# The first layer's logits from three bfloat16 parts, and number and weight stored apart from z

### Which function is being tuned?

```python
def _moe2_ref(x, w_gate, w_output_gate, w1, w2):
    N, D = x.shape
    E = w_gate.shape[1]
    logits = x @ w_gate
    e_idx = np.argmax(logits, axis=1)
    logits_s = logits - logits.max(-1, keepdims=True)
    probs = np.exp(logits_s)
    probs /= probs.sum(-1, keepdims=True) + 1e-09
    gate_w = probs[np.arange(N), e_idx]
    eom = 1.0 / (1.0 + np.exp(-(x @ w_output_gate)))
    out = np.zeros((N, D), dtype=np.float32)
    for e in range(E):
        mask = e_idx == e
        ...
        h = np.maximum(x[mask] @ w1[e], 0.0)
        ye = h @ w2[e]
        out[mask] = gate_w[mask, None] * eom[mask, e, None] * ye
    return out.astype(np.float32)
```

### What was edited?

The gate's weight is split once into three bfloat16 parts. Each block's transposed z is split into three as well: ScalarE copies part 0 out of PSUM, VectorE subtracts it from z, ScalarE copies part 1 from the rest, VectorE writes part 2 as what is left. The parts and the rest lie in the buffers of the scan's inputs. The logits are twelve bfloat16 matmuls (part 0 against three weight parts, part 1 against two, part 2 against one, for each half and each 128 tokens), and the sum over the three column groups is taken by VectorE when it reads them. The logits move from behind hidden chunk 3 to behind chunk 6, and the choice and the weight behind chunk 7; the places go between the two halves of `down`, and their arithmetic behind the next block's x_lo. z is stored as soon as it is out of PSUM; number and weight go to the same rows in a second transfer.

```diff
...
         wg2 = sb("wg2", [P, DH, 2 * E])
+        wg2_bf = sb("wg2_bf", [P, DH, 3, 2 * E], BF16)
         live = sb("live", [P, NB + NS1])
...
         flags_a = f_in[:].rearrange("p a t d -> p (a t d)")
+        z_rest = flags_v[:, 0:NB * D]
+        z_p2 = flags_v[:, NB * D:NB * D + NB * D // 2].bitcast(BF16)
+        z_p0 = flags_a[:, 0:NB * D // 2].bitcast(BF16)
+        z_p1 = flags_a[:, NB * D // 2:NB * D].bitcast(BF16)
         sig_flat = sig[:].rearrange("p a h w -> p (a h w)")
...
         h_lo = sb("h_lo", [P, FC, NB * P], F32R)
-        z = sb("z", [P, NB, D + PAY])
-        zT = sb("zT", [P, NB, DH, P])
+        z = sb("z", [P, NB, D])
+        z_pay = sb("z_pay", [P, NB, PAY])
         lg = sb("lg", [P, NB, 2 * E])
...
+                apart(pool, m1["zev"], g1 * NB + NB)
+                at = known(g1 * (NB * P) - NB * P, 0, (NS1 - NB) * P)
+                pool.dma_start(z_rows[bass.ds(at, NB * P), 0:D].rearrange("(t p) d -> p t d", p=P),
+                               z[:]).then_inc(m1["store"], 16)
+            def pay_z(g1):
                 apart(pool, m1["pay"], g1)
-                pool.dma_start(z_rows[bass.ds(known(g1 * (NB * P) - NB * P, 0, (NS1 - NB) * P), NB * P), :].rearrange("(t p) d -> p t d", p=P),
-                               z[:]).then_inc(m1["store"], 16)
+                at = known(g1 * (NB * P) - NB * P, 0, (NS1 - NB) * P)
+                pool.dma_start(z_rows[bass.ds(at, NB * P), D:D + PAY].rearrange("(t p) d -> p t d", p=P),
+                               z_pay[:]).then_inc(m1["paid"], 16)
...
                 with pool.If(g > 0):
+                    pay_z(g)
                     list_z(g)
+                    apart(pool, m1["paid"], g * 16)
                     apart(pool, m1["listed"], g * (16 * NB))
...
+            def z_part0(g1):
+                act.wait_ge(m1["zt"], g1)
+                nc.scalar.copy(z_p0, zt_ps[:, 0:NB * D]).then_inc(m1["zp0"], 1)
+            def z_part1(g1):
+                act.wait_ge(m1["zrest"], g1)
+                nc.scalar.copy(z_p1, z_rest).then_inc(m1["zp1"], 1)
             def z_out(g1):
                 for s in range(NB):
                     act.wait_ge(m1["z"], g1 * NB + (s + 1))
-                    nc.scalar.copy(z[:, s, 0:D], z_ps[s][:, 0:D]).then_inc(m1["zev"], 1)
+                    nc.scalar.copy(z[:, s, :], z_ps[s][:, 0:D]).then_inc(m1["zev"], 1)
...
                     z_out(g)
-                hidden(m1, g, range(0, 6))
+                hidden(m1, g, range(0, 2))
+                with act.If(g > 0):
+                    z_part0(g)
+                hidden(m1, g, range(2, 4))
+                with act.If(g > 0):
+                    z_part1(g)
+                hidden(m1, g, range(4, 6))
                 split()
-                hidden(m1, g, range(6, 7))
+                hidden(m1, g, range(6, FC))
                 with act.If(g > 0):
                     exps(g)
-                hidden(m1, g, range(7, FC))
...
                 pe.wait_ge(m1["zev"], g1 * NB + NB)
+                apart(pe, m1["step"], g1 * MS + (MS - 5))
                 for s in range(NB):
...
                     for h in range(DH):
-                        last = nc.tensor.matmul(g_ps[:, s * 2 * E:(s + 1) * 2 * E], zT[:, s, h, :], wg2[:, h, :],
-                                                start=(h == 0), stop=(h == DH - 1))
+                        o = (s * DH + h) * P
+                        for n, part in enumerate((z_p0, z_p1, z_p2)):
+                            c = (3 - n) * 2 * E
+                            last = nc.tensor.matmul(g_ps[:, s * 6 * E:s * 6 * E + c], part[:, o:o + P],
+                                                    wg2_bf[:, h, 0:3 - n, :].rearrange("p c k -> p (c k)"),
+                                                    start=(h == 0 and n == 0), stop=(h == DH - 1 and n == 2),
+                                                    skip_group_check=True)
                 last.then_inc(m1["lg"], 1)
...
                     turn_z(g)
-                hidden(m1, g, ws, range(2, 4))
+                hidden(m1, g, ws, range(2, 7))
                 with pe.If(g > 0):
                     logits_z(g)
-                hidden(m1, g, ws, range(4, 7))
+                hidden(m1, g, ws, range(7, FC))
+                turn_rows(m1, g + 1)
+                down(m1, g, ws, [(0, 0)])
                 with pe.If(g > 0):
                     places_z(g)
-                hidden(m1, g, ws, range(7, FC))
-                turn_rows(m1, g + 1)
-                down(m1, g, ws)
+                down(m1, g, ws, [(1, 1)])
...
             one(v.tensor_scalar(one_lb[:], lb[:], -1.0, 1.0, ALU.mult, ALU.add)).wait()
+            for c in range(3):
+                one(v.tensor_copy(wg2_bf[:, :, c, :], wg2[:])).wait()
+                if c < 2:
+                    one(v.tensor_tensor(wg2[:], wg2[:], wg2_bf[:, :, c, :], ALU.subtract)).wait()
...
-            def z_turned(g1):
-                dve.wait_ge(m1["zt"], g1)
-                v.tensor_copy(zT[:], zt_ps[:, 0:NB * D]).then_inc(m1["ztev"], 1)
-            MS = 17
+            def z_first(g1):
+                dve.wait_ge(m1["zp0"], g1)
+                v.tensor_tensor(z_rest, zt_ps[:, 0:NB * D], z_p0, ALU.subtract).then_inc(m1["zrest"], 1)
+            def z_second(g1):
+                dve.wait_ge(m1["zp1"], g1)
+                v.tensor_tensor(z_p2, z_rest, z_p1, ALU.subtract).then_inc(m1["ztev"], 1)
             def expert1(g1):
-                st = Steps(m1["step"], g1 * MS)
+                st = Steps(m1["step"], g1 * MS + MS)
                 gate = lg[:, :, 0:E]
                 def wide(t):
                     return t[:, :, None].to_broadcast([P, NB, E])
                 dve.wait_ge(m1["lg"], g1)
-                v.tensor_copy(lg[:], g_ps[:, 0:NB * 2 * E]).then_inc(m1["lgev"], 1)
+                v.tensor_reduce(lg[:], g_ps[:, 0:NB * 6 * E].rearrange("p (s c k) -> p s k c", s=NB, c=3), AX_X,
+                                ALU.add).then_inc(m1["lgev"], 1)
                 dve.wait_ge(m1["lgev"], g1)
...
                                 negate=True).then_inc(m1["expi"], 1)
-                st(v.tensor_copy(z[:].bitcast(U32)[:, :, D:D + 1],
+                apart(dve, s_listed, g1)
+                st(v.tensor_copy(z_pay[:].bitcast(U32)[:, :, 0:1],
                                  inv1[:, bass.ds(g1 * NB, NB)].rearrange("p (a b) -> p a b", b=1)))
                 assert st.n == MS - 9
             def weight1(g1):
-                st = Steps(m1["step"], g1 * MS)
+                st = Steps(m1["step"], g1 * MS + MS)
                 st.n = MS - 9
...
                                           op1=ALU.mult)).wait()
-                v.reciprocal(z[:, :, D + 1:D + 2].rearrange("p a b -> p (a b)"), den[:]).then_inc(m1["pay"], 1)
+                v.reciprocal(z_pay[:, :, 1:2].rearrange("p a b -> p (a b)"), den[:]).then_inc(m1["pay"], 1)
                 assert st.n == MS - 6
             def place1(g1):
-                st = Steps(m1["step"], g1 * MS)
+                st = Steps(m1["step"], g1 * MS + MS)
                 st.n = MS - 6
...
                 with dve.If(g > 0):
-                    z_turned(g)
-                hidden(m1, g, range(2, 4))
+                    z_first(g)
+                hidden(m1, g, range(2, 5))
+                with dve.If(g > 0):
+                    z_second(g)
+                hidden(m1, g, range(5, FC))
                 with dve.If(g > 0):
                     expert1(g)
-                hidden(m1, g, range(4, 7))
-                with dve.If(g > 0):
                     weight1(g)
-                hidden(m1, g, range(7, FC))
+                turned(m1, g + 1)
                 with dve.If(g > 0):
                     place1(g)
-                turned(m1, g + 1)
                 split()
-            one(v.memset(z[:, :, D + 2:D + PAY], 0.0))
-            dve.sem_inc(m1["step"], MS)
+            one(v.memset(z_pay[:, :, 2:PAY], 0.0))
+            dve.sem_inc(m1["step"], 2 * MS)
             for m in (m1, m2):
                 dve.sem_inc(m["hev"], HB)
             turned(m1, 0)
             moe_loops(dve, 1, first, piece=low_part)
-            z_turned(BLOCKS1)
+            z_first(BLOCKS1)
+            z_second(BLOCKS1)
             expert1(BLOCKS1)
             weight1(BLOCKS1)
             place1(BLOCKS1)
-            dve.wait_ge(m1["step"], MS * (BLOCKS1 + 1))
+            dve.wait_ge(m1["step"], MS * (BLOCKS1 + 2))
             one(v.scalar_tensor_tensor(out=cnt_f[:], in0=rank0[:], scalar=-float(P), in1=next_rank[:], op0=ALU.mult,
...
```

More of the change, by code:

```diff
@@ L347, in moe_sems @@
                      "zt",
+                     "zp0",
+                     "zrest",
+                     "zp1",
                      "ztev",
@@ L361, in moe_sems @@
                      "place",
-                     "listed"]
+                     "listed",
+                     "paid"]
             return {n: sem(f"m{m}_{n}") for n in names}
@@ L460, in _ @@
```

(5 more changed lines are left out.)

### Where does the old version spend its time?

One profiled execution on the slowest core, in us unless ns is written; L12 is line 12 of the kernel. 1 busy time (PEld: TensorE's weight loads), 2 busy tenths in 40 slices (PEclk: granted clock), 3 DMA queues, 4 the chain that ended last, 5 costly groups with the idle time before them and its releaser, 6 DMA issues.

```text
span 1362.1 us, 34797 instructions
## 1 busy us (share of the span) xinstructions
PE 1218.7 (89%) x10168; PEld 1197.2 (88%) x10169; DVE 807.2 (59%) x2523; ACT 556.5 (41%) x1378; POOL 424.0 (31%) x511
## 2 busy tenths in 40 slices
PE   6986453789999999999999995999999999999996
PEld 6885343779999999999999984999999999999996
DVE  7997777947666666676666754443534455443332
ACT  3443222025335434453454432544544555444442
POOL 1002000013443434334334342333334334343333
PEclk9996666569999999999999996999999999999998
DMA  8994100001312223121313141331311331311111
GB/s 250 294 293 155 62 0 0 0 24 39 101 45 94 78 69 100 43 97 47 101 39 108 31 108 48 103 109 43 102 47 44 104 103 40 104 47 42 45 47 40
DMA packets 72452, 110.50 MB, mean 81 GB/s; under 512 B 10446, under 2 KB 57297, under 8 KB 72434
## 3 DMA queue, kind: packets, MB, share of 16 engines
q1 hardware_dynamic: 43090, 54.82, 12.1%
q0 software_dynamic: 18624, 44.60, 11.1%
q10 hardware_dynamic: 10720, 10.88, 2.5%
HBM read 78.34 MB, written 33.37 MB: 82 GB/s over the span
## 4 chain that ended last, share of the span: by engine, by line
PE 76%; DVE 10%; issue 7%; DMA 4%; POOL 1%; ACT 1%; DVEq 1%; POOLq 0%; ACTq 0%; SPq 0%
PE wide L957 30%; PE bank L945 25%; PE wide_a L945 8%; PE bank L936 3%; PE bank L922 3%; PE wide_a L974 2%; DVE state L1102 2%; DMA rows<-z_rows,idx 2%; DVE feed L1089 2%; DVE x_in L1149 1%; PE wide_a L967 1%; DMA z_rows<-z 1%; DVE worse_bf L1142 1%; DVE best L1141 1%; DMA rows<-y_rows,idx 1%
## 5 line engine op out<-in xcount | busy, mean ns | idle before, releaser
L1378 DVE SCALAR_TENSOR_TENSOR h_lo<-bank,h_hi 128x256 fp32r<-128x256 f32 x510 | 207.1, 423 | 380.8 <-ACT h_hi L707 370.4
L957 PE MATMUL wide<-w_hi,h_hi 128*128 128x256 f32 x1304 | 369.1, 283 | 0.0
L957 PE MATMUL wide<-w_lo,h_hi 128*128 128x256 f32 x1304 | 361.8, 277 | 0.0
L957 PE MATMUL wide<-w_hi,h_lo 128*128 128x256 f32 x1304 | 361.7, 277 | 0.0
L945 PE MATMUL bank<-x_hi,w_hi 128*128 128x256 f32 x1020 | 293.0, 287 | 10.8 <-issue 7.4
L945 PE MATMUL bank<-x_hi,w_lo 128*128 128x256 f32 x1020 | 285.4, 280 | 0.0
L945 PE MATMUL bank<-x_lo,w_hi 128*128 128x256 f32 x1020 | 285.2, 280 | 0.0
L707 ACT ACTIVATE h_hi<-bank 128x256 fp32r<-128x256 f32 x510 | 190.5, 384 | 201.5 <-PE bank L945 182.2
L957 PEld LDWEIGHTS wide<-w_hi,h_lo 128*128 128x128 f32 x1304 | 245.7, 188 | 0.0
L957 PEld LDWEIGHTS wide<-w_lo,h_hi 128*128 128x128 f32 x1304 | 245.4, 188 | 0.0
L957 PEld LDWEIGHTS wide<-w_hi,h_hi 128*128 128x128 f32 x1304 | 245.1, 188 | 0.1
(11 more groups left out here) (222 smaller groups left out, 1953.9 us busy)
## 6 DMA issues: line engine op xcount, KB each, us to landing
w_raw<-in_moe_w_dram SPq DMA_DIRECT2D x32, 1024.0 KB, 7.7
z_rows<-z POOLq DMA_DIRECT2D x40, 260.0 KB, 2.9
f_in<-in_f_logit_dram SPq DMA_DIRECT2D x19, 512.0 KB, 5.5
x_in<-in_x_dram SPq DMA_DIRECT2D x19, 512.0 KB, 6.1
y_rows<-y_tok ACTq DMA_DIRECT2D x19, 512.0 KB, 3.9
rows<-z_rows,idx POOLq DMA_INDIRECT x92
out_dram<-o_rows,token_id POOLq DMA_INDIRECT x90, 2.5
rows<-y_rows,idx POOLq DMA_INDIRECT x82
```

The source lines that it names most:

```text
L957: last = nc.tensor.matmul(z_ps[s][:, 0:D], hs[:, k, s * P:(s + 1) * P], w2_of(w, ws, k), start=(k == 0 and n == 0), stop=(k == FC - 1 and ...
L1378: v.scalar_tensor_tensor(out=h_lo[:, k, :], in0=h_ps[k % HB][:, 0:NB * P], scalar=0.0, in1=h_hi[:, k, :].bitcast(F32), op0=ALU.max, op1=AL ...
```

### How fast was the old version?

| quantity | value |
|---|---|
| time, median of 3 runs | 1364.18 us (1363.79 to 1364.72) |
| profiled execution, its span | 1363.67 us, 1362.1 us |
| busy over the span: TensorE, its weight loads, VectorE, ScalarE, GpSimd | 1218.7, 1197.2, 807.2, 556.5, 424.0 us |
| chain that ended last, by engine | TensorE 76%, VectorE 10%, issue 7%, DMA 4% |
| hidden relu on ScalarE (L707), mean | 384 ns |
| hidden subtraction on VectorE (L1378), mean | 423 ns |
| a hidden chunk on TensorE (498.00 to 498.68 us in the timeline) | 0.68 us |
| store of z with number and weight (L589), issue on GpSimd | 766 ns |

### What did the forecast say?

TensorE was taken to set the first layer's pace, busy 278.85 of 280 us. The terms summed as 1364 + 6 + 5 + 2 = 1377 us; the forecast was 1375 us, range 1348 to 1394.

### What happened to the run time?

Run time went up by 1.2%.

The changed kernel takes 1382.57 us (median of 4 runs, 1379.56 to 1383.86) against 1364.45 us for the kernel before on the same chip. The ratio is 1.0118, with a 95% interval of 1.0099 to 1.0136: slower by 18 us. The profiled execution took 1381.52 us, its span 1379.9 us.

What follows compares the result with a forecast made beforehand.

Steps and rivals of the forecast that it cites:

- the logits and their wait: First layer, TensorE at the logits: waits 0.55 us, more than it saved; +0.15 us a block, 6 us.
- the table load: First layer, ScalarE ahead of x_hi: 1.28 us load in half the blocks delays part 2, perhaps 0.3 us each, 5 us.
- Outside the first layer: Layer's end and weight preparation: longer drain 1.5 us, preparing the weight's parts under 1 us; 2 us in the sum.
- The logits give back 0.4 us a block: First layer, TensorE: twelve bfloat16 matmuls at 0.4 us replace eight float32 passes; 16 us back over 40 blocks.
- The chain of copies and subtractions: ScalarE and VectorE ahead of the logits: links of 0.60 or 0.68 us, part 2 at 5.85, TensorE there near 5.3.
- GpSimd's store and listing: GpSimd's store of z and listing: they have slack, so no stall comes from them.
- If the parts are ready by 5.3 us: Strongest opposite case, first layer: logits wait for nothing, 16 us stay, about 1350 us; faster was given 0.33.
- The drain at the layer's end: End of the first layer: the longer drain adds 1.5 us.
- The preparation of the weight's parts: Splitting the gate's weight into its parts: adds under 1 us.

### Why was the prediction right in direction and wrong in its terms?

The forecast was 1375 us (its terms add up to 1377), slower with a chance of 0.58, within 1348 to 1394 us; measured were 1382.57 us. The direction and the range held. The shares of the causes did not, and errors of opposite sign cancelled. For the first layer the forecast was +6 for the logits and their wait and +5 for the table load, 11 us; measured were about -5.5 and +15.3, and 9.5 us together. With the load at the forecast 5 us the first layer would have come out even, so that the direction held was partly luck. Outside the first layer 2 us were forecast and 8.4 measured.

**The main cause.** It costs 15.3 us: in half of the blocks a table load of 1.28 us now runs late on ScalarE, ahead of the next block's x_hi. The load stood ahead of x_hi before the change as well, but x_lo was then ready 1.65 us before TensorE needed it. The change put the exp of the choice behind the last relu, where it waits 2.5 us for the later choice, and the load and x_hi wait with it. That lateness alone leaves x_lo 1.23 us of slack; the load uses it up, and x_lo, the places and the weight split come late on VectorE. TensorE then waits for a bank, for part 2 and for x_lo, and a block takes up to 13.9 us instead of 12.89. With x_hi taken ahead of the exp, and all else kept, the kernel took 1367.31 us and the first layer 519.8 instead of 535.1 us; with the exponential left out, so that no load is there, the kernel took 1366.93 us at the unchanged order. With float32 logits but the late choice it took 1377.45 us against 1364.91; 8 us of that lie in the first layer, where blocks with the load were about 0.4 us longer, so the late load costs without the parts too.

**The second cause.** The logits waited for part 2, about 0.37 us in a block without the load and 0.70 in one with it. With that subtraction one place earlier on VectorE the kernel took 1366.09 us, 13.8 us less in the first layer. With both reorderings it took 1352.21 us against 1366.37 for the kernel before.

**The sum as measured, first layer.** 525.6 us before, less 19.3 for the shorter logits (what the kernel with both reorderings gains), plus 13.8 for the wait for part 2, plus 15.3 for the load ahead of x_hi, is 535.4; the trace has 535.1. This says that the two losses add up.

**The rest.** The spans of the two traces differ by 17.8 us: 9.5 of them are the first layer's, 2.7 lie ahead of it, 2.2 between the layers and 3.5 in the second layer. So nearly half of the slowdown comes from stages that neither cause explains.

Point by point:

- *The logits give back 0.4 us a block, 16 us in all.* Right, and a little small: twelve matmuls take 0.32 us where eight passes took 0.81, and the first layer without the two losses is 19.3 us shorter.
- *The chain of copies and subtractions ends at 5.85 us after the block's first hidden matmul, TensorE arrives at 5.3 and waits 0.55: more than it saved, +6 us.* The chain was read rightly; in a block without a load part 0 ended at 2.60, the rest at 3.32, part 1 at 4.31, the fifth subtraction at 5.05, part 2 at 5.65 us. But its end was 0.2 us early and the logits were 0.08 us shorter. The term is a difference of two near sizes, so its sign turned: 12.89 against 13.01 us, a gain of 5 us in 40 blocks where a loss of 6 was forecast.
- *The load delays x_lo and VectorE, perhaps 0.3 us in 16 to 20 blocks, 5 us.* The mechanism was right, and this was the term that was mis-sized most: it measured 15 us (17 with the load taken out). The forecast added up one delay, that of part 2 (0.33 us, as it turned out). It had seen that x_lo ends about when TensorE wants it and that VectorE is held until 3 us into the next block, but gave no time to x_lo's wait, to that of the bank, nor to the slower matmul after each.
- *GpSimd's store and listing stall nothing.* Right: with them unchanged and the two waits gone, TensorE was busy 279.72 of 280 us.
- *If the parts are ready by 5.3 us, the logits wait for nothing and the time is about 1350 us.* Part 2 was ready at 5.65 us. With the wait removed alone the kernel took 1366.09 us, since the load's cost stayed; with x_hi ahead of the exp as well it took 1352.21.
- *The drain at the layer's end costs 1.5 us.* It cost 2.2: from the first layer's last matmul to the second layer's first hidden one it took 24.2 against 22.0 us, and 22.9 with float32 logits.
- *The preparation of the weight's parts costs under 1 us.* Its five instructions are 0.9 us busy. The first layer began 2.7 us later in the changed kernel's trace, but the traces with the change begin anywhere from 288.2 to 291.5 us, and those of before at 287.9 and 288.2, so not all of the 2.7 is the change's.
- *Not in the sum: the second layer.* It took 3.5 us more in this trace, though none of its instructions changed. About ten more groups of matmuls ran there at the slower of two paces (last section), which makes some 4 us; what sets the pace was not tried.

The Trainium skill, on the page "ScalarE: Activation LUTs", section "What ACT_TABLE_LOAD costs", gives about 1283 ns for the load and about 1380 ns of drain. The trace agrees on the load (1283 ns mean) and not on the drain: x_hi starts 1.30 us after the load's start (462.63 to 463.93), and for this case the measurement decides. The same page's section "Table sets: the hidden batching unit" says that a load is paid when the set changes and that relu and copy lie in every set. Here the load comes five blocks in a row though the blocks hold nothing but exp, relu and copies, and it goes away when the exp does.

### What carries over to other kernels?

A table load is an instruction in the queue like any other: before an instruction with a long wait is put ahead of one, look how much slack the tiles behind it have. Here x_lo had 1.65 us, the later place left 1.23, and the load of 1.28 us took the rest. Once the slack is gone, a delay on a helper engine is paid at each tile that comes late (here x_lo, a bank and part 2), so count the tiles, not the delay. And where a shorter step gets a longer chain in front of it, place the last link by the moment at which TensorE arrives: one subtraction put ahead of another was worth 14 us here.

### What did the runs show of the hardware that was not expected?

- In the second layer the 48 matmuls of a full `down` group take either 5.43 or 5.62 us, and the 48 hidden ones 5.33 or 5.54, at a granted clock of 1.00 and without a wait between them; a block so takes 11.34, 11.75 or a mixture. The difference is spread evenly: starts follow by 0.113 us in a fast group and by 0.118 in a slow one. Of the 38 full `down` groups 13 and 15 were slow in the two traces of the kernel before, and 23 to 28 in the six with the change, also in the one with float32 logits. What sets the pace stays open.
- A bfloat16 logits matmul costs TensorE 0.027 us (0.32 us for twelve), though its record is 0.17 to 0.19 us long; a float32 pass with the 16 gate columns cost 0.10 us (0.81 for eight).
